# Another order of loads in the attention stage, and the first tiles' matmuls and LayerNorm spread differently

## The diff under test

The order in which SyncE issues the loads of a round changes. Before: local q and k of round i+1, local v of round i, strided q and k of i+1, strided v of i, weights of i+1. After: local v of i, strided q and k of i+1, weights of i+1, strided v of i, local q and k of i+2. The waits on semaphores are the same ones. Ahead of round 0, local q and k of round 1 are issued before the first weights, and the strided v of round 0 comes after the second weights. The loads of the constants move from after step 0 into step NI - 2. GpSimd rounds weights in groups 0 and 3 and takes the rest in groups 1 and 4; before, it did both in group 2 and both in group 5. FIRST_UP starts with more chunks, and three chunks of tile 1 are left for after the transposes of tile 0. The maximum, exponential, LayerNorm statistics and centring of tile 0 are spread over four groups.

```diff
+            def load_consts():
+                sp.dma_start(g_row[:, :], g_ln.rearrange("(o f) -> o f", o=1).to_broadcast([P, FF])).then_inc(ld_const, 16)
+                sp.dma_start(bias_rows[:, :], modality_bias.rearrange("m e -> (m e)").rearrange("(o n) -> o n", o=1)
+                             .to_broadcast([P, 2 * E])).then_inc(ld_const, 16)
+                sp.dma_start(wg[:, :].rearrange("p (c e) -> p c e", c=KC)[:, :, 0:E],
+                             w_gate.rearrange("(c p) e -> p c e", p=P)).then_inc(ld_const, 16)
+
+                sp.dma_start(mod_i.rearrange("p (t w) -> p t w", w=2),
+                             modality.bitcast(I32).rearrange("(t p w) -> p t w", p=P, w=2)).then_inc(ld_const, 16)
+
             def step(i):
 
-
-                if not (static(i) and i == NI - 1):
-                    sp.wait_ge(in_turned, 6 * i + 3)
-                    load_qk(i + 1, 0)
                 if not (static(i) and i == 0):
                     sp.wait_ge(summed, 6 * i - 3)
                     load_v(i, 0)
                 if not (static(i) and i == NI - 1):
                     sp.wait_ge(in_turned, 6 * i + 6)
                     load_qk(i + 1, 1)
+                    sp.wait_ge(w_rounded, 2 * i + 1)
+                    load_w(i + 1)
+                if static(i) and i == NI - 2:
+                    load_consts()
                 if not (static(i) and i == 0):
                     sp.wait_ge(summed, 6 * i)
-                    load_v(i, 1)
-                if not (static(i) and i == NI - 1):
-                    sp.wait_ge(w_rounded, 2 * i + 1)
-                    load_w(i + 1)
+                load_v(i, 1)
+                if not (static(i) and i >= NI - 2):
+                    sp.wait_ge(in_turned, 6 * i + 9)
+                    load_qk(i + 2, 0)
 
             for kind in range(2):
                 load_heads(sp, q, q_raw[kind], 0, kind)
             sp.wait_ge(zeroed, 1)
             load_v(0, 0)
-            load_v(0, 1)
+            sp.wait_ge(in_turned, 3)
+            load_qk(1, 0)
             load_w(0)
             step(0)
-            sp.dma_start(g_row[:, :], g_ln.rearrange("(o f) -> o f", o=1).to_broadcast([P, FF])).then_inc(ld_const, 16)
-            sp.dma_start(bias_rows[:, :], modality_bias.rearrange("m e -> (m e)").rearrange("(o n) -> o n", o=1)
-                         .to_broadcast([P, 2 * E])).then_inc(ld_const, 16)
-            sp.dma_start(wg[:, :].rearrange("p (c e) -> p c e", c=KC)[:, :, 0:E],
-                         w_gate.rearrange("(c p) e -> p c e", p=P)).then_inc(ld_const, 16)
-
-            sp.dma_start(mod_i.rearrange("p (t w) -> p t w", w=2),
-                         modality.bitcast(I32).rearrange("(t p w) -> p t w", p=P, w=2)).then_inc(ld_const, 16)
-            with sp.Fori(1, NI - 1) as i:
+            with sp.Fori(1, NI - 2) as i:
                 step(i)
+            step(NI - 2)
             step(NI - 1)
 
 
...
-            def rest_w(i, m):
+            def round_w(i, m):
 
                 if m == 0:
                     pool.wait_ge(ld_w, 32 * (i + 1))
                 cols = bass.ds(i * HALF + m * KC * FF, HALF)
                 pool.tensor_copy(w_hi[:, cols], w_raw[:, cols]).then_inc(w_rounded, 1)
+
+            def rest_w(i, m):
+
                 pool.wait_ge(w_rounded, 2 * i + m + 1)
+                cols = bass.ds(i * HALF + m * KC * FF, HALF)
                 pool.tensor_tensor(w_lo[:, cols], w_raw[:, cols], w_hi[:, cols].bitcast(F32), ALU.subtract).then_inc(split_w, 1)
 
             def step(i):
                 for g in range(NG):
                     normalise(i, g)
-                    if g == 2:
-                        rest_w(i, 0)
-                    if g == 5:
-                        rest_w(i, 1)
+                    if g in (0, 3):
+                        round_w(i, g // 3)
+                    if g in (1, 4):
+                        rest_w(i, g // 3)
 
             steps(pool, step, False)
 
...
             return ins
 
 
-        FIRST_UP = {(NI - 1, 2): [(0, 0, 0), (0, 0, 1)], (NI - 1, 3): [(0, 0, 2), (0, 0, 3)],
-                    (NI - 1, 4): [(0, 1, 0), (0, 1, 1)], (NI - 1, 5): [(0, 1, 2), (0, 1, 3)],
-                    (NI, 0): [(1, 0, 0)], (NI, 1): [(1, 0, 1)], (NI, 2): [(1, 0, 2), (1, 0, 3)],
-                    (NI, 3): [(1, 1, 0), (1, 1, 1), (1, 1, 2), (1, 1, 3)]}
+        FIRST_UP = {(NI - 1, 2): [(0, 0, 0), (0, 0, 1), (0, 0, 2)], (NI - 1, 3): [(0, 0, 3), (0, 1, 0), (0, 1, 1)],
+                    (NI - 1, 4): [(0, 1, 2), (0, 1, 3)], (NI - 1, 5): [(1, 0, 0), (1, 0, 1)],
+                    (NI, 0): [(1, 0, 2)], (NI, 1): [(1, 0, 3)], (NI, 2): [(1, 1, 0)]}
 
         def first_or(t, first, other):
 
...
                 pe.wait_ge(k_out, 6 * NI)
             if static(t) and t == 0 and half == 1:
                 pe.wait_ge(split_w, 2 * (2 * chunks[0] + half) + 1)
-            if static(t) and t == 1 and half == 0 and chunks[0] == 0:
-                pe.wait_ge(exped, GA)
+            if static(t) and t == 1 and chunks[0] == 0:
+                pe.wait_ge(exped, GA - 1 + half)
             if half == 0 and chunks[0] == 0:
                 pe.wait_ge(xh_ready, t + 1)
                 pe.wait_ge(xl_ready, t + 1)
...
                     if static(i) and i == NI - 1 and g in (0, 2):
                         act.wait_ge(o_out, 2 * NG)
                         split_x(act, g // 2)
-                    if static(i) and i == NI and g == 0:
+                    if static(i) and i == NI - 1 and g == 5:
                         exp_h(act, 0)
 
             for kind in range(2):
...
                         take_p(*lagged(i, g, 3))
                     if static(i) and i == NI - 1 and g in (1, 3):
                         rest_x(dve, g // 2)
+                    if static(i) and i == NI - 1 and g == 5:
+                        solu_max(dve, 0)
                     if static(i) and i == NI and g == 0:
-                        solu_max(dve, 0)
+                        solu_scale(dve, 0)
+                    if static(i) and i == NI and g == 1:
+                        solu_stats(dve, 0)
                     if static(i) and i == NI and g == 2:
-                        solu_tile(dve, 0)
+                        solu_centre(dve, 0)
 
             for n in range(4):
                 take_k(*third(n))
...
                     turn_x2(t - 2)
                 if inside(t, 1):
                     turn_ln(t - 1)
+                if at(t, 1):
+                    up_tile(pe, t, 1, range(1, KC))
                 if at(t, SNAP + 2):
                     turn_logits(0)
                 if not (static(t) and t < 2):
```

More of the change, by code:

```diff
@@ L644, in solu_max @@
             dve.tensor_reduce(nmax_h, first_or(t, h_ps0, h_ps)[:, :], AX.X, ALU.max, negate=True).then_inc(hmax_ready, 1)
[L646 to L651, removed]
-            solu_t = first_or(t, solu0, solu)
[L654 to L669, removed]
@@ new lines, in solu_linked, with solu_scale @@
+        def solu_linked(dve, ins, n):
+            ins.then_inc(solu_link, 1)
+            dve.wait_ge(solu_link, n)
+        def solu_scale(dve, t):
+            dve.wait_ge(eh_ready, t + 1)
+            solu_linked(dve, dve.tensor_scalar(sume_h, sum_h, EPS_SUM, None, ALU.add), 5 * t + 1)
+            solu_linked(dve, dve.reciprocal(inv_h, sume_h), 5 * t + 2)
+            wait(dve, ln_turned, 2 * t)
+            solu_linked(dve, dve.scalar_tensor_tensor(out=first_or(t, solu0, solu), in0=first_or(t, h_ps0, h_ps)[:, :],
+                                                      scalar=inv_h, in1=first_or(t, e_h0, e_h),
+                                                      op0=ALU.mult, op1=ALU.mult), 5 * t + 3)
@@ L670, in solu_tile, with solu_stats, solu_centre @@
+        def solu_stats(dve, t):
+            for half in range(2):
+                ins = dve.bn_stats(bn_parts[:, 6 * half:6 * half + 6],
+                                   first_or(t, solu0, solu)[:, half * HALF:(half + 1) * HALF])
+            solu_linked(dve, ins, 5 * t + 4)
+            pause(dve)
+            solu_linked(dve, dve.bn_aggr(mean_var, bn_parts), 5 * t + 5)
+        def solu_centre(dve, t):
+            solu_t = first_or(t, solu0, solu)
             wait(dve, rstd_ready, t)
@@ L673, in solu_tile @@
                                      op0=ALU.subtract, op1=ALU.mult).then_inc(ln_ready, 1)
+        def solu_tile(dve, t):
+            if inside(t, -1):
+                rest_x(dve, t + 1)
+            solu_scale(dve, t)
+            if at(t, NT - 1):
+                lead_rest_x(dve, 0, 0)
+                lead_rest_x(dve, 0, 1)
+            solu_stats(dve, t)
+            solu_centre(dve, t)
         def inside(t, lag):
```

## The program it belongs to

```python
scores = scale * q @ k.T                    # 4 batches, 8 heads, 576 tokens, head size 64
# heads 0-3: mask "local" (the last 32 keys); heads 4-7: mask "strided" (same residue modulo 32)
attn = softmax(where(mask, scores, -1e9)); a = attn @ v
x = a as 2304 tokens x 512
h = x @ w_in                                # 512 -> 1024
solu = h * softmax(h)
x = layernorm(solu, eps=1e-6) * g_ln @ w_out        # 1024 -> 512
e = argmax(x @ w_gate + modality_bias[modality])    # one of 8 experts for each token
out = gate * (relu(x @ w1[e]) @ w2[e])
```

## Where the time went without the edit

| | |
|---|---|
| median of three runs | 610.0 us (609.83 to 611.75) |
| profiled execution: its time, its span | 609.83 us, 607.8 us |
| PE busy | 580.2 us, 95% of the span |
| DVE, ACT, POOL busy | 317.1, 226.8, 152.6 us |
| chain that ended last: PE, SyncE's queue, DMA | 82%, 7%, 5% |

### Profiler output for the unedited kernel

One profiled execution on the slowest core, in us unless ns is written; L12 is line 12 of the kernel. 1 busy time (PEld: TensorE's weight loads), 2 busy tenths in 40 slices (PEclk: granted clock), 3 DMA queues, 4 the chain that ended last, 5 costly groups with the idle time before them and its releaser, 6 DMA issues.

```text
span 607.8 us, 11089 instructions
## 1 busy us (share of the span) xinstructions
PE 580.2 (95%) x3555; PEld 476.0 (78%) x3556; DVE 317.1 (52%) x746; ACT 226.8 (37%) x709; POOL 152.6 (25%) x170
## 2 busy tenths in 40 slices
PE   5989999999999999999999999999999999999995
PEld 3667777777888788888888878988889984488894
DVE  5979999977556685666556631348412010120210
ACT  3757888853233333343334322222112121121220
POOL 5646666661100011222432210110100111101001
PEclk9989999999999999999999999999999999999998
DMA  9657677500000044000000000000870115400000
GB/s 191 137 146 162 164 166 167 141 21 1 35 17 17 18 169 160 19 17 17 35 17 17 17 18 18 33 17 19 304 299 17 48 35 188 151 7 33 15 17 34
DMA packets 68875, 47.21 MB, mean 78 GB/s; under 512 B 54744, under 2 KB 56760, under 8 KB 68848
## 3 DMA queue, kind: packets, MB, share of 16 engines
q1 hardware_dynamic: 64560, 40.49, 23.7%
q0 software_dynamic: 1920, 5.77, 2.6%
q10 hardware_dynamic: 2368, 0.59, 0.5%
HBM read 37.40 MB, written 9.96 MB: 78 GB/s over the span
## 4 chain that ended last, share of the span: by engine, by line
PE 82%; SPq 7%; DMA 5%; issue 2%; DVE 2%; POOL 0%; ACT 0%; POOLq 0%
PE pair L988 17%; PE pair L602 17%; PE bank L602 16%; PE bank L1003 15%; DMA arena<-in_k 5%; PE pair L1096 3%; SPq L436 2%; PE pair L1687 2%; PE pair L1665 2%; PE pair L725 2%; PE pair L753 2%; SPq L461 2%; PE bank L1116 1%; PE pair L709 1%; PE bank L736 1%
## 5 line engine op out<-in xcount | busy, mean ns | idle before, releaser
L988 PE MATMUL pair<-x_hi,lead_hi 128*128 128x256 f32 x288 | 82.0, 285 | 0.0
L988 PE MATMUL pair<-x_lo,lead_hi 128*128 128x256 f32 x288 | 81.5, 283 | 0.0
L988 PE MATMUL pair<-x_hi,lead_lo 128*128 128x256 f32 x288 | 81.5, 283 | 0.0
L1564 POOL TENSOR_TENSOR rstd<-ln_small 128x1 f32 (+1 forms) x18 | 25.4, 1413 | 169.9 <-DVE ln_small L671 169.9
L1059 POOL DMA_INDIRECT out<-work,lead_sidx x18 | 17.9, 992 | 187.6 <-ACT work L1043 156.5
L602 PE MATMUL pair<-w_hi,x_hi 128*128 128x512 f32 x144 | 58.6, 407 | 0.1
L602 PE MATMUL bank<-w_hi,lnT_hi 128*128 128x512 f32 x144 | 56.3, 391 | 1.1 <-DVE lnT_lo L1290 1.1
L602 PE MATMUL pair<-w_hi,x_lo 128*128 128x512 f32 x144 | 56.5, 392 | 0.0
L988 PEld LDWEIGHTS pair<-x_hi,lead_hi 128*128 128x128 f32 x288 | 55.2, 192 | 1.3 <-issue 0.8
L602 PE MATMUL pair<-w_lo,x_hi 128*128 128x512 f32 x144 | 56.1, 390 | 0.0
L602 PE MATMUL bank<-w_lo,lnT_hi 128*128 128x512 f32 x144 | 56.0, 389 | 0.0
(11 more groups left out here) (239 smaller groups left out, 1221.1 us busy)
## 6 DMA issues: line engine op xcount, KB each, us to landing
entry<-in_moe_w SPq DMA_DIRECT2D x12, 1024.0 KB, 9.9
arena<-in_q SPq DMA_DIRECT2D x32, 144.0 KB, 3.2
x_dram<-work SPq DMA_DIRECT2D x18, 256.0 KB, 2.0
arena<-in_moe_w SPq DMA_DIRECT2D x8, 512.0 KB, 7.5
arena<-in_k SPq DMA_DIRECT2D x28, 144.0 KB, 3.3
arena<-in_v SPq DMA_DIRECT2D x16, 144.0 KB, 2.6
work<-in_v SPq DMA_DIRECT2D x16, 135.0 KB
arena<-in_moe_w_in SPq DMA_DIRECT2D x8, 256.0 KB, 3.2
```

The source lines that it names most:

```text
L988: ins = pe.matmul(lead_h_ps[n % 2][:, jj * BLK:(jj + 1) * BLK], a[:, w], b[:, x], start=(passes == 1), stop=(passes == 3 * KC))
L1564: pool.tensor_tensor(rstd[:, bass.ds(t, 1)], var_eps, minus_half, ALU.pow).then_inc(rstd_ready, 1)
```

## Timing with the edit

The edit saved 1.2% of the run time.

The changed kernel took 602.91 us (median of four runs, 602.11 to 603.19) against 609.91 us for the kernel before (median of four, 609.44 to 611.75): 7.0 us less. The ratio is 0.9877, with a 95% interval of 0.9855 to 0.9900. The profiled execution took 602.11 us with a span of 600.1 us.

What follows compares the result with a forecast made beforehand. Late q and k bound the attention rounds, then PE's own work would. Start 4, steady rounds 4 and transition 1.2 made 9.2 us, rounded down to 8.5: 601.5 us, range 597 to 606.

Steps and rivals of the forecast that it cites:

- The start: First two rounds: constants' issues leave the chain and round 1's q and k go earlier; 4 us, including some clock loss.
- The steady rounds: Attention rounds: weights issued earlier let q and k arrive sooner, PE sets the round; about 0.8 us each, 4 over five.
- it waits there anyway: SyncE's wait for the values matmul, 13.4 us in six times: weights issued before it take 1.47 us from ahead of q and k.
- The transition: After the rounds, PE rests while the chain passes lnT_hi and lnT_lo; three chunks of tile 1 fill the hole, 1.2 us.
- What was feared: Slower case, chance 0.04: late first weights and constants near the end cost PE time, clock falls another round (1.8 us); 612.5 us.
- the first weights' later landing: Round 0: the first weights arrive later and hold GpSimd; the reason given for rounding 9.2 us down to 8.5.
- The constants at the end, ahead of a strided v: Near the end, in the slower case: constants loaded ahead of a strided v cost more PE time than is saved.

Runs made afterwards that it cites:

- the first experiments: The kernel before with one edit each: next weights issued ahead of strided v, 613.97 us; constants' loads moved to step NI - 2, 605.56; GpSimd's rounding early, 604.56.

## Afterwards

### Why the prediction was right in its sum, and where its steps missed

**The outcome.** The forecast was 601.5 us, in a range of 597 to 606; the kernel took 602.91 us, a gain of 7.0 us of the 8.5 forecast. The main cause of the gain is that SyncE's single queue now issues q and k early enough that TensorE no longer waits for them. Two things had held them back: the wait of the weights' issue for GpSimd's late rounding, and the constants' loads behind it. With only the rounding moved from group 2 to group 0 (and the rest of GpSimd's work with it), the kernel before fell from 609.73 to 604.56 us, 5.2 us; with only the constants moved, to 605.56 us, 4.2 us. With the early rounding and the weights issued ahead of the strided v, and nothing else changed, it took 603.35 us against 609.81 beside it, 6.5 of the 7 us.

**The start (forecast 4 us, measured 4.7 by round 2).** The size was right, the cause half right. The forecast named the constants' loads and the new place of q and k of round 1. The constants do matter: moved alone, they brought 4.2 us (605.56 us). But before them stood a wait of 4.8 us of the weights' issue for GpSimd's rounding, which the forecast did not use. In the chain of waits of the kernel before, the constants' issues from 22.32 us are the continuation of this:

```profile
20.86 0.56 POOL w_hi L579
21.44 0.36 SPq L467
```

The rounding moved alone brings the same start: round 2 at 46.07 us against 46.39 with the constants moved. The two close one hole and do not add. Round 1's q and k ahead of the first weights gave nothing that can be seen: the first strided scores of round 0 start at 17.49 us, 17.43 before. Ahead of them TensorE was idle 0.93 us for the transfer of k; now it is idle 0.64 us for VectorE's copy of k. The lower clock was part of this term: behind TensorE's idle 2.37 us at 32.7 us the granted clock was 0.50 from 34 to 37 us, its lower level (1.2 GHz), and 1.00 again from 38 us. TensorE was busy for 15.6 us in a round that takes it 13.7 at the upper level. In the changed kernel that idle time and that dip are both absent. The Trainium skill, page "TensorE: Matmul & The Clock Gate", section "HAM oscillation — how this bites in real kernels", says that a wait for a DMA can send TensorE back to its lower clock. This place agrees; the waits of which the page says it are longer than the 2.37 us that were enough here.

**The steady rounds (forecast 4 us over five rounds, measured 2.8 over four and 0.3 in the fifth).** The forecast said that SyncE waits before the strided v anyway, so the weights could be issued in that time for free, and that TensorE's 13.7 us would then set the round. The limit was right: a round fell from 14.6 to 13.9 us, with TensorE busy 13.72, so 0.7 us were gained in each where the forecast had about 0.8. The step that failed is "it waits there anyway". The weights' issue has a semaphore wait of its own, for the rounding in group 2, and put ahead of the strided v it moved that wait ahead of the strided v and of the local q and k: with the order alone changed, SyncE stood 23.2 us in seven times, the rounds grew to 15.5 us and the kernel took 613.97 us, 4.2 us more than before. With the early rounding as well, that loss was gone: 603.35 us with the new order, 604.56 without it, a difference that the noise does not clear. In the trace with both, no wait for k is left in the steady rounds; with the early rounding alone there are 1.9 us. GpSimd's new schedule stood in the diff; the forecast left it out of the sum. That the term came out near was luck in this respect: the change holds both parts.

**The transition (forecast 1.2 us, measured nothing).** The forecast saw TensorE idle for lnT_lo, 1.06 us in one piece, and three chunks of matmuls that now fill that place; they do. But these chunks were taken out of the groups ahead of the transposes, so TensorE arrives there before VectorE has centred tile 0 and is idle 0.94 + 0.33 us instead. From 125.67 to 134.84 us the chain of waits of the changed kernel runs over VectorE alone, with the LayerNorm operations of tile 0 in it, so VectorE sets this place. From the first matmul of x @ w_in to the first with w_out it took 22.30 us before and 22.40 after, and with the old transition put back, the changed kernel took 602.49 us against its 602.91.

**What was feared.** For the first weights' later landing the forecast took 0.7 us off its sum. It held nothing: GpSimd rounds them at 17.17 us, right behind its first normalisation. The constants at the end, ahead of a strided v, cost nothing that shows: early rounding and weights first, with the constants left where they were, took 603.35 us against the whole change's 602.91. The same two times say that the new place of the local q and k, of the constants and the new transition together add 0.4 us by the medians to those two parts, which is within the noise.

**What stays open.** With the constants alone or the rounding alone changed, the steady rounds took 14.32 and 14.18 us, though the order of loads in them was that of the kernel before, whose rounds took 14.62. The rounding alone moves work in these rounds too; the constants do not, and what they changed there was not found. It may be no effect at all: each figure is one trace, 0.3 us in each of four rounds is 1.2 us, and the runs of the kernel before differ among themselves by 5.8 us. Nor is it settled how much of the gain the order adds in the full change: with the weights put back behind the strided v, the time was 603.01 us, but the profiled execution's rounds were 14.35 us long with 1.9 us of waits for k in them. Nor was the new place of the local q and k in the round tried alone.

### What to carry to other kernels

An engine that issues loads in program order is a chain of waits: before an issue is moved forward, read which semaphore it waits for and when that one fires, since every load behind it inherits that wait. When the producer of the semaphore has slack (GpSimd was busy 9 of 14 us in a round), look first at moving the producer: here that alone gained 5.2 us, where reordering the queue alone lost 4.2. Two causes of one hole do not add, so price them by taking each away alone; and filling a hole with work taken from ahead of it helps only if the engine that set the hole is earlier as well.

### What the runs showed of the hardware

The kernels whose rounds wait for transfers also scatter more. The 15 runs of the kernel before beside the first experiments range from 606.62 to 612.39 us, 5.8 us; the nine with the order alone changed from 611.45 to 617.33, 5.9 us; the four of the changed kernel from 602.11 to 603.19, 1.1 us; the four of it with the old transition from 602.12 to 603.04, 0.9 us. The same holds within one trace: rounds 2 to 5 took 14.41 to 14.83 us before and 13.90 to 13.95 after. That the waits make the scatter was not tested.

The granted clock also fell in some traces and not in others at the same place. In all eight traces TensorE waits once for VectorE's slot_col between 416 and 430 us, 1.8 us long. In four of them (the changed kernel with the weights last is one) the clock falls behind that wait, in that trace to 0.50 from 421 to 423 us, the lower level; in the other four (the kernel before with rounding early and weights first is one) it stays at 1.00. Here are these two, with the same 23.18 us of TensorE's busy time (stretch, length, busy time of each engine, granted clock near the end):

```profile
400.00:425.00 25.00, 23.18 (x146) 20.92 (x146) 17.06 (x53) 4.79 (x8) 1.94 (x2) 0.93 0.17 53
```

```profile
400.00:425.00 25.00, 23.18 (x152) 20.92 (x151) 17.08 (x53) 4.24 (x8) 1.94 (x2) 1.00 0.21 71
```

From w_out's first matmul to the end the four traces with the fall took 463.65 to 463.85 us, the four without it (the kernel before and the changed one among them) 462.15 to 462.25. So two executions can differ by 1.5 us from this alone, a comparison of spans has to look at the clock row first, and medians of four or five runs that lie under 1.5 us apart, as 602.49, 602.91, 603.01 and 603.35 do, are not ranked by these runs.
